# Token sums of tiles 1 to 3 turned by VectorE blocks and transfers within SBUF instead of by TensorE

## What was changed

Tile 0 is left as it was. For tiles 1 to 3, `turn_u`, `ut_high` and `ut_low` are replaced. VectorE transposes each 32x32 square of a part in place (`u_blocks`), writing to the new buffer `ublk`. The SyncE queue then issues 16 transfers for each part (`spread_blocks`), each of 32 partitions x 4 x 32 float32, which move the squares to their places in the new buffer `uT`. `ut_high_spread` and `ut_low_spread` read `uT` in SBUF where the old ones read PSUM. The token products of tiles 2 and 3 move from behind chunks 3, 4 and 6 to behind chunks 1, 2 and 3. The halves of a part are made behind chunks 5, 7 and 9 for all tiles (before: 2, 3 and 4 for tile 1). In the SyncE queue the transfers of tile 1 stand ahead of the last three loads of weights, and those of tiles 2 and 3 ahead of the store of the tile in progress. A scratch area for transfers is set to 1024 bytes.

```diff
+        ublk = sb("ublk", [P, ST, DM])
+        uT = sb("uT", [P, ST, DC, P])
...
-        AT_TOK2 = ((0, 1, 2), (3, 4, 6), (3, 4, 6))
-        AT_TURN = ((2, 3, 4), (5, 7, 9), (5, 7, 9))
+        AT_TOK2 = ((0, 1, 2), (1, 2, 3), (1, 2, 3))
+        AT_HALVES = ((5, 7, 9), (5, 7, 9), (5, 7, 9))
+        QB = 32
...
+            def spread_blocks(t, s):
+                sp.wait_ge(u_blocked, ST * (t - 1) + s + 1)
+                if t >= 2:
+                    sp.wait_ge(ut_lo, ST * (t - 1) + s + 1)
+                for i in range(P // QB):
+                    for j in range(P // QB):
+                        blocks = ublk[QB * i:QB * i + QB, s, :].rearrange("p (d q) -> p d q", q=P)
+                        sp.dma_start(uT[QB * j:QB * j + QB, s, :, QB * i:QB * i + QB],
+                                     blocks[:, :, QB * j:QB * j + QB]).then_inc(ut_in[s], 16)
...
+            load_weights(0, len(loads) - 3)
+            for s in range(ST):
+                spread_blocks(1, s)
+            load_weights(len(loads) - 3, len(loads))
+            store(0)
+            for t in range(2, TILES):
+                for s in range(ST):
+                    spread_blocks(t, s)
+                store(t - 1)
+            store(LAST)
...
+            def ut_high_spread(t, s):
+                act.wait_ge(ut_in[s], 256 * t)
+                act.activation(xkr[:, t % 2, 0, :, P * s:P * s + P], uT[:, s, :, :], ACT.Copy).then_inc(ut_hi, 1)
...
+            def u_blocks(t, s):
+                dve.wait_ge(u_made, ST * t + s + 1)
+                if t >= 2:
+                    dve.wait_ge(ut_in[s], 256 * (t - 1))
+                dve.transpose(ublk[:, s, :].rearrange("p (c q) -> p c q", q=P), x_tile(t, s)).then_inc(u_blocked, 1)
+
+            def ut_low_spread(t, s):
+                dve.wait_ge(ut_hi, ST * t + s + 1)
+                part = xkr[:, t % 2, :, :, P * s:P * s + P]
+                dve.tensor_tensor(part[:, 1, :, :], uT[:, s, :, :], part[:, 0, :, :].bitcast(F32),
+                                  ALU.subtract).then_inc(ut_lo, 1)
...
                         u_sum(t + 1, AT_TOK2[t].index(c - 1))
-                    if t + 1 < TILES and c - 1 in AT_TURN[t]:
-                        ut_low(t + 1, AT_TURN[t].index(c - 1))
+                        u_blocks(t + 1, AT_TOK2[t].index(c - 1))
+                    if t + 1 < TILES and c - 1 in AT_HALVES[t]:
+                        ut_low_spread(t + 1, AT_HALVES[t].index(c - 1))
...
-                    if t + 1 < TILES and c in AT_TURN[t]:
-                        turn_u(t + 1, AT_TURN[t].index(c))
```

More of the change, by code:

```diff
@@ L165, in fused_block_kernel @@
                                                        sem("o_chunk"), sem("o_done"), sem("y_made"))
+        u_blocked, ut_in = sem("u_blocked"), [sem(f"ut_in{z}") for z in range(ST)]
         stored = sem("stored")
@@ L348, in _, with load_weights, store @@
                 load_means(sp, n)
[L349 to L355, removed]
+            def load_weights(first, last):
+                for i, (slot, col, free) in enumerate(loads[first:last], first):
+                    if free is not None:
+                        sp.wait_ge(*free)
+                    if i >= 8:
+                        sp.wait_ge(w_ready, len(GROUPS) * LG + i - 7)
+                    sp.dma_start(raw(slot), weights[:, col, :]).then_inc(raw_in[i % 8], 16)
+            def spread_blocks(t, s):
[7 more added lines that the diff above has]
+                                     blocks[:, :, QB * j:QB * j + QB]).then_inc(ut_in[s], 16)
+            def store(t):
                 for s in range(ST):
@@ L846, in _ @@
                     n = CC * t + c
-                    if t + 1 < TILES and c - 1 in AT_TURN[t]:
-                        ut_high(t + 1, AT_TURN[t].index(c - 1))
+                    if t + 1 < TILES and c - 1 in AT_HALVES[t]:
+                        ut_high_spread(t + 1, AT_HALVES[t].index(c - 1))
                     for m in range(SUB, 2 * SUB):
@@ L1600 @@
     from concourse.bass_utils import run_bass_kernel_spmd as _run
-    nc = _bacc.Bacc("TRN2", target_bir_lowering=False, num_devices=1)
+    nc = _bacc.Bacc("TRN2", target_bir_lowering=False, num_devices=1, dynamic_dma_scratch_size=1024)
     q, k, v = (_np.asarray(inputs[n]) for n in ("q", "k", "v"))
```

## The computation

```python
def _moe2_ref(x, w_tok1, w_tok2, w_ch1, w_ch2):
    xt = x.transpose(0, 2, 1)
    h = np.maximum(xt @ w_tok1, 0.0) @ w_tok2
    u = x + h.transpose(0, 2, 1)
    h2 = np.maximum(u @ w_ch1, 0.0) @ w_ch2      # 512 -> 1536 -> 512
    return u + h2
```

## The kernel as it stood

| what | value |
|---|---|
| median of 3 runs | 478.39 us (477.86 to 480.28) |
| profiled execution, its own time | 477.86 us |
| its span | 476.1 us |
| TensorE busy | 467.1 us, 98% |
| VectorE busy | 201.8 us, 42% |
| ScalarE busy | 148.9 us, 31% |
| TensorE's share of the chain that ended last | 92% |
| `turn_u` transpositions (L1421) | 48, 232.8 to 409.0 us |
| low part of the third hidden chunk of tile 1 (L1216) | starts at 317.36 us |
| store of a part of a tile (`out_x<-X`), median from issue to landing | 2.9 us |

### Its profile

How to read it: one execution, slowest core, us unless ns; L and a number is a source line. 1 busy time by engine, 2 the same in 40 slices (tenths; PEclk the granted TensorE clock), 3 DMA queues, 4 the chain that set the end, 5 groups by cost and what they waited for, 6 DMA issues and landing times.

```text
span 476.1 us, 7596 instructions
## 1 busy us (share of the span) xinstructions
PE 467.1 (98%) x3056; PEld 402.1 (84%) x3056; DVE 201.8 (42%) x333; ACT 148.9 (31%) x357; POOL 145.4 (31%) x154
## 2 busy tenths in 40 slices
PE   8899999999999999999999999999999999999996
PEld 6557888788878888898889889898898988999995
DVE  6765757454454545753477333122222222121112
ACT  3854455564446445332222221010120111110110
POOL 3889796523254313552457303000000000000000
PEclk9999999999999999999999999999999999999999
DMA  8998642112221004122242011020001000020002
GB/s 286 289 328 266 178 126 72 49 53 67 67 67 33 1 1 143 55 67 73 83 111 68 0 28 40 1 66 1 0 1 55 13 0 1 0 67 0 1 0 66
DMA packets 22897, 33.61 MB, mean 71 GB/s; under 512 B 1936, under 2 KB 12880, under 8 KB 22864
## 3 DMA queue, kind: packets, MB, share of 16 engines
q1 hardware_dynamic: 22432, 32.74, 23.0%
q10 hardware_dynamic: 432, 0.40, 0.3%
HBM read 29.10 MB, written 3.15 MB: 68 GB/s over the span
## 4 chain that ended last, share of the span: by engine, by line
PE 92%; POOL 4%; DMA 2%; issue 1%; SPq 1%; DVE 0%; ACT 0%; POOLq 0%
PE psum L1230 28%; PE psum L1232 27%; PE psum L1231 27%; PE psum L1307 2%; PE psum L1269 2%; DMA VW<-in_vwin 2%; PE psum L1290 2%; POOL Wa L431 1%; PE psum L1421 1%; PE psum L1426 1%; PE psum L1249 1%; POOL xkr L441 1%; POOL Xr L423 1%; POOL Pr L412 1%; DVE X L1222 0%
## 5 line engine op out<-in xcount | busy, mean ns | idle before, releaser
L1230 PE MATMUL psum<-xkr,Wa 128*128 128x384 f32 x320 | 109.9, 343 | 0.8 <-POOL Wa L431 0.8
L1232 PE MATMUL psum<-xkr,Wa 128*128 128x384 f32 x320 | 107.7, 337 | 0.0
L1231 PE MATMUL psum<-xkr,Wa 128*128 128x384 f32 x320 | 107.4, 336 | 0.0
L1230 PE MATMUL psum<-Wa,hid 128*128 128x512 f32 x192 | 77.3, 403 | 0.0
L1232 PE MATMUL psum<-Wa,hid 128*128 128x512 f32 x192 | 76.0, 396 | 0.0
L1231 PE MATMUL psum<-Wa,hid 128*128 128x512 f32 x192 | 75.5, 393 | 0.0
L862 ACT ACTIVATE hid<-psum 128x384 fp32r<-128x384 f32 x48 | 23.6, 492 | 161.2 <-PE psum L1232 161.2
L1216 DVE SCALAR_TENSOR_TENSOR hid<-psum,hid 128x384 fp32r<-128x384 f32 x48 | 26.8, 558 | 110.4 <-ACT hid L862 110.3
L1230 PEld LDWEIGHTS psum<-xkr,Wa 128*128 128x128 f32 x320 | 60.1, 188 | 3.9 <-issue 1.4
L1231 PEld LDWEIGHTS psum<-xkr,Wa 128*128 128x128 f32 x320 | 60.2, 188 | 2.1
L1232 PEld LDWEIGHTS psum<-xkr,Wa 128*128 128x128 f32 x320 | 60.0, 188 | 0.0
(11 more groups left out here) (107 smaller groups left out, 644.8 us busy)
## 6 DMA issues: line engine op xcount, KB each, us to landing
RawA<-in_w SPq DMA_DIRECT2D x5, 1024.0 KB, 10.6
RawA<-in_w SPq DMA_DIRECT2D x20, 256.0 KB, 2.7
VW<-in_vwin SPq DMA_DIRECT2D x16, 288.0 KB, 5.5
KT<-in_k SPq DMA_DIRECT2D x8, 400.0 KB, 4.5
Vnat<-in_vnat SPq DMA_DIRECT2D x8, 384.0 KB, 7.5
out_x<-X SPq DMA_DIRECT2D x12, 256.0 KB, 2.9
QT<-in_q SPq DMA_DIRECT2D x14, 192.0 KB, 4.8
RawT<-in_w SPq DMA_DIRECT2D x10, 256.0 KB, 3.7
```

The costliest lines, as they stand in the source:

```text
L1230: pe.matmul(dst, left[0], right[0], start=start, stop=False)
L1231: pe.matmul(dst, left[0], right[1], start=False, stop=False)
L1232: return pe.matmul(dst, left[1], right[0], start=False, stop=stop)
```

## Expected

The prediction took TensorE to bound the kernel where the change acts: nine turns at 0.46 us save 4.1 us, giving 474.3, plus 0.7 us for short waits makes 475.0 us; in 8 of 10 cases between 473.6 and 485.

## On the chip

The edit saved 0.92% of the run time.

The kernel after takes 473.58 us (median of 9 runs, 472.94 to 476.30) against 478.39 us before (476.70 to 480.28, with six more runs beside those shown above). The ratio is 0.9908, with a 95% interval of 0.9883 to 0.9932: 0.9% faster. The profiled execution of after spans 472.5 us.

What follows compares the result with a forecast made beforehand.

Steps and rivals of the forecast that it cites:

- TensorE bounds the stage: Last stage: TensorE busy for all 50 us of tile 1 at full clock, so work taken from it comes off the end.
- What a turn costs: TensorE, each of nine turns of four transpositions: 0.37 us between matmul starts plus 0.09 us longer matmul, 0.46 us.
- The allowance for short waits: 0.7 us added to 474.3 us for short waits, with moved loads of weights at most slightly late.
- the transfers would be in time: SyncE queue: 48 transfers in some 34 us less 2.9 for landing, 0.64 us each; issue 0.5 to 0.65 us, mostly in time.
- The way to slower: At 0.88 us an issue, third part ten us late, TensorE waits some 5 us in each of three tiles: about 489 us.
- The chance of 0.33 for slower: Whole kernel: the chance given to a result slower than before by over 0.5%.

## Review

### Why the prediction was right, and which of its terms were off

**The main cause.** The kernel is faster because TensorE, busy without a gap in this stage, no longer does 36 transpositions there. With everything else of the change kept and the transpositions put back, their result unread, the kernel took 477.22 us against 477.46 us for the kernel before, a ratio of 0.9990 (0.9964 to 1.0017). The three tiles in question were then 1.27, 1.25 and 1.26 us longer than with the change: 3.78 us, 0.42 us for each of nine turns of four transpositions. The kernel before with the new order of the work alone took 477.64 us, a ratio of 1.0005, so the order is not the cause. A small second part, 0.27 us, is a pause of TensorE that went with the turns: in the first of the three tiles a token product had to wait for VectorE, and VectorE for the turn. This pause is in the trace of the kernel before and in that of the new order alone, and neither in that of the change nor in that with the transpositions put back.

**That TensorE bounds the stage** held. Its busy time is 53.0 of 53 us between 309 and 362 us of the trace after, as before. What is taken from such an engine comes off the end whole: three tiles lost 1.60, 1.21 and 1.21 us, 4.02 us in all.

**What a turn costs** was forecast as 0.46 us, from the distance between the starts of the matmuls around it (0.37) plus the longer matmul behind it (0.09). It was 0.42 us, measured by the put-back, and 0.40 us by the two later tiles, 1.21 / 3, in which the new order costs 0.04 to 0.05 us of its own. Over the chunk behind the last turn the starts give 2.77 us with it and 2.34 us without, 0.43 us. Nine turns were thus worth 3.78 us and not 4.1. That the whole came out as 4.02 us is in part luck: the pause in the first tile, 0.27 us, was not in the forecast. The first tile's 1.60 us are made up of 1.27 us of transpositions, 0.27 us of the pause and 0.06 us from the new places of the work.

**The allowance for short waits**, 0.7 us, was too much. With the transpositions left out and nothing put in their place (so that the data stay unturned), the three tiles took 62.12, 54.30 and 54.29 us, against 62.11, 54.36 and 54.35 with the change: blocks and transfers together give back about 0.1 us, and TensorE had no wait that was new. The allowance is half of the 1.4 us between the forecast of 475.0 us and the measured 473.58. The rest is not from these three tiles: the medians are 4.81 us apart, the tiles of the two traces 4.02. The measured ratio of 0.9908 (0.9883 to 0.9932) is worth about 4.4 us, with an interval of 3.3 to 5.6 us that holds both. The stretch ahead of the stage, which the change doesn't touch, took from 244.9 to 246.0 us in four traces and 247.9 and 248.0 us in two. So 473.58 us stands at the very edge of the forecast's range, which began at 473.6 us: the range was open to the side of slower, and left almost no room for the transfers to cost nothing.

**That the transfers would be in time** was right, for other numbers than were given. An issue was estimated at 0.5 to 0.65 us, with room for 0.64. From issue to issue it took 0.66 to 0.68 us. By the forecast's own numbers the third part would then have been late, 319.4 + 48 x 0.67 + 2.9 = 354.5 us where ScalarE wanted it at about 353.4, so this step came out by two errors that offset each other, which is luck. The first blocks were ready at 316.5 us instead of 319.4. Of these 2.9 us, 1.1 are the tile's earlier start (308.11 instead of 309.20); for the rest, VectorE made the first sum and its blocks ahead of the low part of the third hidden chunk, which began at 317.69 us. The typical landing, 1.8 us, was also shorter than the 2.9 us of a store, but the last transfer of this part took 3.5 us. ScalarE in fact waited 2.06 us for the third part in tile 1, and 1.02 us of its idle time was left before that would have delayed the next hidden chunk. The Trainium skill, "DMA: Bandwidth & Descriptors", section "Why small descriptors are slow (HBM only)", says that transfers within SBUF don't pay the penalty of small pieces. No run here compares small with large pieces within SBUF. What the trace shows is how little these cost: the pieces of 128 bytes landed in 1.8 us, and the queue's share of the 16 engines rose from 23.0% to 26.5% of the span for 20,736 more packets, which is (0.265 x 472.5 - 0.230 x 476.1) x 16 / 20,736 = 0.012 us of an engine for each. By the byte they were not cheap: 2.37 MB more in these 251 us of engine time is 9.4 KB per us, where the queue's 32.74 MB before, mostly loads from HBM, took 0.230 x 476.1 x 16 = 1752 us, 18.7 KB per us. The issuing was the scarce thing, not the moving.

**The way to slower** was real. With 21 transfers for each part instead of 16 the kernel took 487.8 us, where the forecast's slower case, made for an issue of 0.88 us, had 489. Per tile it had the sizes wrong: in the longest of its four executions (492.2 us) TensorE waited 5.20, 2.37 and 2.73 us, not 5 each, but the tiles grew by 8.21, 2.68 and 4.62 us, as the granted clock was lower around the first and the third wait. So about a third more transfers turns 0.9% of gain into 2.2% of loss. The chance of 0.33 for slower stood for an edge that was really near.

### What to carry to other kernels

Where one engine is busy without a gap, price what a change takes from it by the distance between the starts of its instructions, and expect that price at the end, whole. Look also for what the removed work held up on other engines: here it was 0.27 us on top of 3.78. Then ask when the replacement is whole, with the queue's distance from issue to issue times the number of transfers, and compare that with the moment at which an in-order engine will want it: with 48 transfers at 0.67 us the wait of ScalarE had 1 us left, and with 63 the kernel took 14 us more. Fewer and larger transfers, or issues spread over two queues, might widen such a margin; neither was tried here.

### What the hardware showed that was not expected

- An issue of a transfer of 32 partitions x 4 x 128 bytes holds SyncE's queue for 0.60 us (0.585 least), more than a load of 256 KB in 128 pieces, 0.43 us, though it moves 16 KB.
- In the kernel with 21 transfers for each part, after a wait of 5.20 us, TensorE's granted clock was 0.64 and then 0.67 over two stretches of 5 us, and 1.00 again behind them. TensorE runs at 2.4 GHz at 1.00 and has 1.2 GHz as its lower level, so these are stretches spent partly at either. The tile lost 8.2 us for 5.2 us of waiting. Around a wait of 2.37 us in the same execution the clock stayed at 1.00 and the tile lost 2.7 us; around one of 2.73 us it was 0.83 over 10 us and the tile lost 4.6.
- VectorE's transposition of a part, 128 x 512 float32 in squares of 32x32, took 0.71 us, about as much as a sum of the same size (0.69 us). The Trainium skill, "VectorE: DVE Perf Modes", section "The three transpose paths", says that VectorE turns only blocks of 32x32 and not a full 128x128; the 16 transfers for each part, which put the squares in their places, are this kernel's price for that.
